# Reordering the pair weights and the last pair's weighing in a fused attention and MLP kernel, and splitting one wait

## What was changed

Three things are changed, all in the order of steps or in a wait. In the tiles, "weights" of a pair no longer stands at the end of the pair's last tile but behind the first norm slot of the next tile; where that slot is empty, the order is the old one. In `woven`, the last pair's "mult" stands ahead of the third "up". On TensorE the first "down" waits for the last but one pair's "mult" ahead of its block t = 0 and for the last pair's ahead of t = 1, and no longer for both at the start.

```diff
-    x = 0
+    x, weights = 0, []
     for n in range(TILES):
...
-        MIXTURE += norm[0]
+        MIXTURE += norm[0] + weights
+        weights = []
         if n + 2 < TILES:
             MIXTURE.append(("scores", n + 2))
...
         if n % 4 == 3:
             if n >= 7:
                 MIXTURE.append(("share", n // 4 - 1))
-            MIXTURE.append(("weights", n // 4))
+            weights = [("weights", n // 4)]
+    MIXTURE += weights
...
-        order += [("up", 1), ("share", PAIRS - 1), ("up", 2), ("mult", PAIRS - 1)]
+        order += [("up", 1), ("share", PAIRS - 1), ("mult", PAIRS - 1), ("up", 2)]
...
                     if m == 0:
                         pe.wait_ge(s["w_split"], len(PIECES))
-                        pe.wait_ge(s["ont_mul"], b * PAIRS + PAIRS)
...
                     for t in range(2):
+                        if m == 0:
+
+                            pe.wait_ge(s["ont_mul"], b * PAIRS + PAIRS - 1 + t)
                         for ha, wa in PARTS:
```

## What the kernel has to compute

```python
logits = x @ w_gate                                   # 4 experts, K = 2 best per token
w = softmax over the 2 best logits
for e in range(E):
    q, k, v = x @ wq[e], x @ wk[e], x @ wv[e]
    a = softmax(causal(scale * q @ k.T))              # 768 x 768
    out += (w of e, where e is among the best) * (a @ v @ wo[e])

xn = (x - mean) / sqrt(var + 1e-06) * g_ln
y = x + maximum(xn @ w_ch1, 0) @ w_ch2                # 384 -> 1536 -> 384
```

## Where the time went without the edit

| what | before |
|---|---|
| median of 3 runs | 761.39 us (760.12 to 764.64) |
| the profiled execution, own time | 760.64 us |
| its span | 759.0 us |
| PE (TensorE matmul) busy | 716.5 us, 94% |
| DVE (VectorE) busy | 428.4 us, 56% |
| ACT (ScalarE) busy | 257.6 us, 34% |
| POOL (GpSimd) busy | 134.6 us, 18% |
| chain that ended last: PE, DVE, issue, ACT | 77%, 8%, 3%, 3% |

### Profiler output for the unedited kernel

One profiled execution on the slowest core, in us unless ns is written; L12 is line 12 of the kernel. 1 busy time (PEld: TensorE's weight loads), 2 busy tenths in 40 slices (PEclk: granted clock), 3 DMA queues, 4 the chain that ended last, 5 costly groups with the idle time before them and its releaser, 6 DMA issues.

```text
span 759.0 us, 15841 instructions
## 1 busy us (share of the span) xinstructions
PE 716.5 (94%) x6320; PEld 637.4 (84%) x6320; DVE 428.4 (56%) x1093; ACT 257.6 (34%) x661; POOL 134.6 (18%) x192
## 2 busy tenths in 40 slices
PE   6779978999999999899999999989999999989998
PEld 5559856999898976899999996789989898679998
DVE  6975636366655666447566466635665566644222
ACT  1125644222111665322211366522212156532111
POOL 6969172010000012100000001201000000220000
PEclk9999999999999999999999999999999999999999
DMA  9997000016353300003453510000533030000000
GB/s 142 168 305 137 1 1 1 1 30 78 59 86 48 102 1 1 1 1 65 68 80 43 105 42 2 1 2 22 84 44 64 2 104 1 2 1 1 22 22 21
DMA packets 120135, 37.20 MB, mean 49 GB/s; under 512 B 114896, under 2 KB 115680, under 8 KB 120064
## 3 DMA queue, kind: packets, MB, share of 16 engines
q1 hardware_dynamic: 116320, 26.36, 22.4%
q0 software_dynamic: 3744, 9.85, 4.3%
HBM read 25.17 MB, written 4.72 MB: 39 GB/s over the span
## 4 chain that ended last, share of the span: by engine, by line
PE 77%; DVE 8%; issue 3%; ACT 3%; POOL 2%; DMA 1%; SPq 0%; DVEq 0%; POOLq 0%
PE psum L1113 21%; PE psum L1126 19%; PE psum L1017 5%; PE psum L1071 5%; PE psum L1088 4%; PE psum L1054 3%; PE psum L957 3%; PE psum L1037 3%; PE psum L1020 2%; PE psum L973 2%; PE psum L937 2%; PE psum L1039 2%; DVE nm L834 2%; PE psum L1097 1%; PE psum L985 1%
## 5 line engine op out<-in xcount | busy, mean ns | idle before, releaser
L1126 PE MATMUL psum<-w,qk 128*128 128x384 f32 x864 | 179.1, 344 | 7.3 <-DVE osum L856 6.7
L1113 PE MATMUL psum<-qk,w 128*128 128x256 f32 x1296 | 184.9, 287 | 0.0
L1113 PEld LDWEIGHTS psum<-qk,w 128*128 128x128 f32 x1296 | 168.2, 188 | 3.7 <-issue 1.9
L1126 PEld LDWEIGHTS psum<-w,qk 128*128 128x128 f32 x864 | 145.0, 188 | 11.6 <-DVE qk L884 7.5
L884 DVE SCALAR_TENSOR_TENSOR qk<-psum,qk 128x256 fp32r<-128x256 f32 x144 | 60.7, 422 | 154.5 <-ACT qk L681 154.5
L681 ACT ACTIVATE qk<-psum 128x256 fp32r<-128x256 f32 x144 | 55.2, 383 | 238.1 <-PE psum L1113 238.1
L834 DVE TENSOR_REDUCE nm<-psum 128x1 f32<-128x640 f32 (+2 forms) x96 | 59.5, 620 | 30.7 <-PE psum L1042 29.8
L649 ACT ACTIVATE px<-psum,nm 128x640 f32<-128x640 f32 (+2 forms) x96 | 60.8, 633 | 33.3 <-DVE nm L834 32.9
L717 DVE TENSOR_TENSOR qk<-psum,qk 64x384 fp32r<-64x384 f32 (+1 forms) x88 | 48.9, 556 | 35.8 <-ACT qk L605 34.4
L605 ACT ACTIVATE qk<-psum 64x384 fp32r<-64x384 f32 (+1 forms) x88 | 42.9, 488 | 51.7 <-PE psum L1017 34.0
L590 POOL DMA_DIRECT2D out_dram<-x x18 | 10.0, 556 | 259.0 <-DVE x L891 258.6
(11 more groups left out here) (125 smaller groups left out, 969.3 us busy)
## 6 DMA issues: line engine op xcount, KB each, us to landing
q_swap<-qk SPq DMA_DIRECT2D x32, 192.0 KB, 3.2
ld<-in_alpha_dram SPq DMA_DIRECT2D x24, 192.0 KB, 3.2
ld<-in_q_dram SPq DMA_DIRECT2D x24, 192.0 KB, 4.0
ld<-in_k_dram SPq DMA_DIRECT2D x24, 192.0 KB, 4.6
w_in<-in_moe_w_ch_dram POOLq DMA_DIRECT2D x6, 768.0 KB, 10.4
out_dram<-x POOLq DMA_DIRECT2D x18, 192.0 KB, 2.2
ldv<-in_v_dram SPq DMA_DIRECT2D x24, 96.0 KB, 4.3
ldv<-in_v_dram SPq DMA_DIRECT2D x24, 64.0 KB, 3.7
```

Source lines behind the costliest of these rows:

```text
L1113: ins = mm(bank(B_UP[m % 2], MT), w1[:, wa, kt, f * P:(f + 1) * P], xnt[:, xa, kt, c0:c0 + MT], start=kt == 0 and wa == xa == HI, stop=kt ...
L1126: ins = mm(bank(B_ACC[t], DM), hid(m)[:, ha, t * P:(t + 1) * P], w2[:, wa, f, :], start=f == 0 and ha == wa == HI, stop=f == FT - 1 and wa ...
```

## Forecast, written ahead of the run

TensorE was taken to bound the kernel at 94% of the span, its idle time being what can be won. 761.39 - 6.7 = 754.7 us, with the weights' move at zero; range 752.0 to 757.5.

## Measured

The edit saved 1.5% of the run time.

The kernel takes 751.09 us (median of 4 runs, 750.65 to 755.16), the kernel before beside it 763.01 us (median of 4, 760.12 to 765.99): a ratio of 0.9851, 95% interval 0.9806 to 0.9897. The profiled executions have spans of 749.0 us after and 759.0 us before, both at a mean granted clock of 0.993. The medians lie 11.9 us apart and the two profiled spans 10.0 us; the traces account for the 10.0, and the four executions of the kernel before alone spread over 5.9 us.

What follows compares the result with a forecast made beforehand.

Steps and rivals of the forecast that it cites:

- the main mechanism: Start of each batch's MLP: the last pair's multiply, put before the third up product, ends near 312.5; TensorE's wait goes.
- the one that put the move of the weights at nothing: Tiles 16 and 20: the weights' move counted as zero together, between 0.5 us lost and 0.8 us won in a batch.
- The wait at the down product: Start of each batch's MLP: TensorE idle for the last pair's second multiply; removing it wins four times 1.67, about 6.7 us.
- little of the won time arrives: Tile 20: TensorE's wait of 1.08 us shrinks, but the output projection needs GpSimd's low part, which ends only at 305.22.
- VectorE is pushed back by about 0.5 us: Tile 16: the reciprocal follows a projection copy ending at 297.61, delaying VectorE by about 0.5 us.

## Afterwards

### Why the prediction fell short

The kernel became 1.5% faster (751.09 us against 763.01, ratio 0.9851 with 0.9806 to 0.9897). The main cause is that TensorE no longer stands idle at the first down product of each batch: from the start of the third up product to the start of the down product it took 3.01 us before and 1.16 us after, four times, 7.4 of the 10.0 us by which the profiled span fell (759.0 to 749.0). The forecast was 754.7 us, between 752.0 and 757.5: the direction and the main mechanism were right. The step that failed is the one that put the move of the weights at nothing; it won 2.0 us. The wait at the down product was priced 0.7 us too low besides. With both put right the forecast's sum would be 761.39 - 7.4 - 2.0 = 752.0 us; no run assigns the last 0.9 us to 751.09, which is less than executions of this kernel differ by (750.65 to 755.16).

- *The last pair's multiply, put first, removes the wait at the down product.* Right. With the multiply put first alone a batch got 1.30 us shorter and 0.39 us of waiting were left; with the wait split alone it got 0.61 us shorter; both together took 1.85 us from the stretch. Neither alone gives the whole: the order ends the multiply earlier, but still after the third up product, and the split lets three matmuls of the other bank run in the time that is left.
- *That wait is worth 4 x 1.67, about 6.7 us.* Too small by 0.7 us: it was worth 4 x 1.85. The waits of the profile count idle time from the end of the last matmul's row; without a wait, the next row can start before the last one has ended. The third up product's row is 1.32 us long (307.77 to 309.09 us), but the down product behind it started at 308.93, 1.16 us after its start, once nothing was to be waited for. Here the wait cost that overlap of 0.16 us too. It shows again, as 0.17 us, with the multiply put first alone (0.39 us of waiting, a stretch 0.56 us longer than without any).
  The Trainium skill bears on this on its page Perfetto Trace Analysis, section Tensor Engine Instruction (MATMUL, LD_WEIGHTS): the profiler estimates the end of a matmul and does not observe the array draining. The Trainium skill's page TensorE: Matmul & The Clock Gate, section Step-by-step: what each phase is for, says that in a stream the drain of one matmul overlaps the fill of the next. The rows here, a wait of 1.69 us and a stretch longer by 1.85, agree with both; no run here tells how much of the 0.16 us is an estimated end and how much is overlap.
- *At tile 20 (of the 24 tiles of a batch) little of the won time arrives, since the output projection needs GpSimd's low part, which ends only at 305.22 us in the second batch of the trace before.* This is the step that failed. It took the end of the low part as fixed. But the norm's subtraction (0.47 us) had stood on VectorE between the reciprocal and the multiplications that the low part needs, so with the weights moved it left their path too. (The reciprocal is that of the next pair; the multiplications stand behind it only because VectorE's list has them in that order.) Counted from the start of the share's transpose on TensorE, the reciprocal stayed where it was (1.07 and 1.08 us) and the low part began 0.41 us earlier (2.58 us before, 2.17 after). The projection, which had started 0.20 us behind the low part's end without a wait, now waits 0.38 us and starts 0.06 us behind it. So it came 0.41 + 0.14 = 0.55 us earlier: the stretch lost 0.56 us in this batch, 0.47 to 0.56 in the four, 2.0 us in all. With the weights moved at tile 20 alone the stretch fell from 13.64 to 13.07 us, just as with both moved.
- *At tile 16 VectorE is pushed back by about 0.5 us, which cancels tile 20's gain.* The first half is right, the second wrong. The next maximum on VectorE came 0.5 us later than before, measured from the start of the output projection on TensorE, but the transpose of the normed tile came 296.73 - 293.18 = 3.55 us after the output projection's start, as before (299.33 - 295.78). With the weights moved at tile 16 alone the stretch was 13.58 us and the span 759.1 against 759.0. There was slack between VectorE and TensorE: the subtraction that the transpose needs ended 0.59 us ahead of it before and 0.10 us after, so the delay used nearly all of it up and cost nothing. The forecast charged the delay of an engine as if it were the delay of the path.

The forecast set both places together between 0.5 us lost and 0.8 us won in a batch, and the measured 0.5 us won lies within that; but four times 0.8 us is more than its range for the whole left below the sum (754.7 to 752.0), so the range was narrower than its own terms.

The lines on which the point on tile 16 rests, of the kernel after at tile 16:

```profile
293.18 1.31 PE L1090 MATMUL psum<-wo_s,ont 128*128 128x384 f32 x6
...
295.23 0.18 DVE L849 RECIPROCAL rs<-rs 128x4 f32<-128x4 f32 x1 [0.88 <-ACT rs L644]
295.32 0.26 DVE L836 TENSOR_REDUCE nm<-psum 128x1 f32<-128x128 f32 x1
...
296.16 0.47 DVE L873 TENSOR_SCALAR xn<-x,stats,misc 128x384 f32<-128x384 f32 x1
...
296.73 0.55 PE L1099 MATMUL psum<-ident,xn 128*128 128x128 f32 x3
```

and of the kernel before:

```profile
295.78 1.31 PE L1088 MATMUL psum<-wo_s,ont 128*128 128x384 f32 x6
...
297.40 0.29 DVE L834 TENSOR_REDUCE nm<-psum 128x1 f32<-128x128 f32 x1 [0.37 <-PE psum L1042]
...
298.27 0.47 DVE L871 TENSOR_SCALAR xn<-x,stats,misc 128x384 f32<-128x384 f32 x1
...
299.33 0.55 PE L1097 MATMUL psum<-ident,xn 128*128 128x128 f32 x3
```

The maximum stands 1.62 us behind the output projection before and 2.14 us after; the transpose stands at the same 3.55 us. Whether the low part at tile 20 could come earlier still was not tried.

### What to carry to other kernels

When an engine that runs its list in order makes another wait, look whether the awaited operation stands behind one that needs the waiting engine's own next product: here a multiply stood behind the low part of a product that TensorE had still to compute, and moving it forward, with the wait split by the bank that needs it, took 1.85 us from each batch. Price a removed wait on TensorE from start to start of the rows around it, not by the idle time alone. Before a gain is written off against the next operand downstream, look whether the same move brings that operand forward: here the low part came 0.41 us earlier with the subtraction out of its way, and about 0.5 us of a removed wait of 1.08 us arrived. And a delay of an engine that is not the bottleneck costs nothing until its slack, to be read to the next row that TensorE needs it for, is used up (0.49 of 0.59 us at tile 16).

### What the runs showed beyond that

In the first batch TensorE waits 4.4 us for GpSimd ahead of the first output projection, in every kernel of this study. Right behind that wait the granted clock is lower and the projection slower: the six matmuls took 1.80 us there in the kernel before and 1.67 to 2.29 us over the eight profiles, against 1.34 us at the same place of the second batch in each. The stretches of the kernel before, the wait and the 3 us behind it (the granted clock is the third number from the end):

```profile
104.90:109.20 4.30, 0.00 (x0) 0.00 (x0) 0.18 (x1) 0.39 (x2) 4.18 (x3) 1.00 0.00 0
109.20:112.20 3.00, 2.99 (x14) 2.66 (x14) 0.29 (x1) 0.49 (x1) 0.00 (x0) 0.60 0.00 0
```

A mean of 0.60 lies between the two levels, 1.2 and 2.4 GHz, since part of the stretch ran at each. In the profiles, the stretches of lower clock lie in the first 120 us, but for about a microsecond at the very end of some. The executions of one kernel spread with the mean granted clock: of ten with the split wait alone, four at 0.982 to 0.984 took 763.22 to 764.97 us, and six at 0.990 to 0.993 took 758.03 to 760.32 us. This is why pieces of 2 us are read here from the second batch's rows and not from the medians.
